# A two-network kernel whose first network computes six of its 24 tiles in pairs, with seven products in place of eight

### Which function is being tuned?

```python
def reference(x, filt_r, filt_i, w_in, w_out, w_gate, w_val, w_out2):
    # x: 4 x 3008 x 256; filters: 1505 x 256
    X = np.fft.rfft(x, axis=1)
    y = np.fft.irfft(X * (filt_r + 1j * filt_i)[None], n=3008, axis=1)
    t = y.reshape(12032, 256)
    # first network, d_ff 2048
    h = t @ w_in
    t = np.maximum(h, 0.0) ** 2 @ w_out
    # second network, d_ff 1536
    g = t @ w_gate
    return (g / (1 + np.exp(-g)) * (t @ w_val)) @ w_out2
```

### Which lines change?

Tiles 17 to 22 of the first network are computed as three pairs. In a pair the 2 x 2 blocks are: of the weights, the two halves of the 256 input channels and the two halves of the 2048 hidden columns; of the tokens, the two tiles and the two channel halves. Each of the 8 steps of a pair makes four hidden blocks (two tiles, two column halves) with seven products in place of eight, and passes intermediate sums through ScalarE and VectorE (`copy_e1`, `seed_left1`, `seed_right1`, `right_val1`). Its operands need sums of weights (`sum_h`) and of tokens (`sum_y`), which are split as well. Tile 23, the half tile, comes after the pairs. The transforms are all done by step 260. The second network's weights are loaded after the last of the seven-product steps, when the regions come free, and split from five steps into the half tile (`BREAK + 5`, two pieces in three steps), then one piece a step beside the second network's first tile.

```diff
-    STEPS = TILES * NF1
+    PAIRS1 = 3
+    FIRST = TILES - 1 - 2 * PAIRS1
+    TILES1 = list(range(FIRST)) + [TILES - 1]
+    BREAK = FIRST * NF1
+    STEPS = len(TILES1) * NF1
+    HALF1 = NF1 // 2
+    SEVENS1 = PAIRS1 * HALF1
...
-        S1_FROM, S1_EVERY = [None, 2 - FRONT1, 72, 160], [None, 1, 2, 2]
-        S2_FROM, S2_EVERY = [None, 31, 114, 202], [None, 3, 4, 4]
+        S1_FROM, S1_EVERY = [None, 2 - FRONT1, 62, 140], [None, 1, 2, 2]
+        S2_FROM, S2_EVERY = [None, 26, 104, 182], [None, 3, 3, 3]
-        M2_LOAD, M2_FROM, M2_PERIOD = 254, 266, 4
+        A1_LOAD, SUM1_AT, T1_AT, SPLIT1_AT = 222, [228, 236], 261, 265
+        RAW_AT = 243
+        M2_FROM = BREAK + 5
+        Z_AT = BREAK + 9
...
         def m2_at(n):
-            w, phase = divmod(n - M2_FROM, M2_PERIOD)
-            return w if phase == 0 and 0 <= w < M2_PIECES else None
+            i = n - M2_FROM
+            if n < STEPS:
+                return i // 3 * 2 + i % 3 if i >= 0 and i % 3 < 2 else None
+            i = n - STEPS + m2_at(STEPS - 1) + 1
+            return i if i < M2_PIECES else None
...
+            def load_m2(q):
+                sp.wait_ge(seven_done, 7 * SEVENS1)
+                sp.dma_start(m2_raw[:, q:M2_UP:CHUNKS, :], m2_weights[q:M2_UP:CHUNKS].rearrange("w p n -> p w n"))\
+                  .then_inc(m2_loaded[q], 16)
+                for w in range(M2_UP + 2 * q, M2_UP + 2 * (q + 1)):
+                    f = 2 * (w - M2_UP)
+                    sp.dma_start(m2_out_raw[:, f:f + 2, 1, :], m2_weights[w].rearrange("p (f d) -> p f d", f=2))\
+                      .then_inc(m2_loaded[q], 16)
...
+            store_z(FIRST - 1)
+            for k in range(PAIRS1 - 1):
+                store_z1(k, 1)
+                store_z1(k, 0)
+            load_z(0)
+            for q in range(CHUNKS):
+                load_m2(q)
+            store_z1(PAIRS1 - 1, 1)
+            store_z1(PAIRS1 - 1, 0)
+            store_z(FIRST)
...
+            def high_m2(i):
+                w, q = M2_ORDER[i], i // PART
+                act.wait_ge(m2_loaded[q], 16 * 3)
+                if i == 0:
+                    act.wait_ge(z_stored, 16 * (TILES - 1))
...
+            for n in range(STEPS):                       # ScalarE; VectorE's list answers to it
+                if n == BREAK:
+                    for m in range(SEVENS1):
+                        k, h = divmod(m, HALF1)
+                        if m:
+                            high_g1(m - 1, LOW_RIGHT)
+                        copy_e1(m)
+                        seed_left1(m)
+                        if m:
+                            relu1(m - 1, LOW_LEFT)
+                            high_g1(m - 1, LOW_LEFT)
+                        relu1(m, UP_LEFT)
+                        high_g1(m, UP_LEFT)
+                        relu1(m, UP_RIGHT)
+                        high_g1(m, UP_RIGHT)
+                        if k + 1 < PAIRS1:
+                            for p in {1: (0, 1), 2: (2, 3), 3: (4,), 4: (5,), 5: (6,)}.get(h, ()):
+                                high_yq(k + 1, p)
+                        relu1(m, LOW_RIGHT)
...
+                if n in (BREAK + 1, BREAK + 2):
+                    copy_z1(PAIRS1 - 1, BREAK + 2 - n)
...
+                i = m2_at(n)
+                if i is not None:
+                    high_m2(i)
...
+            def seven1(s, bank, weights, tokens, start):
+                k, f = divmod(s, HALF1)
+                product(psum[:, bank, :], w_pair1(weights, f), (yq_hi[k % 2][tokens][:, :], yq_lo(k, tokens)),
+                        start, True).then_inc(seven_done, 1)
...
             for n in range(STEPS):                       # TensorE
+                if n == BREAK:
+                    for m in range(SEVENS1):
+                        h5(m)
+                        h1(m)
+                        if m:
+                            h4(m - 1)
+                            down_both1(m - 1, UP_RIGHT)
+                        h2(m)
+                        h6(m)
+                        if m:
+                            down_both1(m - 1, LOW_RIGHT)
+                        h3(m)
+                        h7(m)
+                        down_both1(m - 1, LOW_LEFT)
+                        down_both1(m, UP_LEFT)
+                    h4(SEVENS1 - 1)
                 up1(n)
+                if BREAK <= n < BREAK + HELD:
+                    down_both1(SEVENS1 - 1, (UP_RIGHT, LOW_RIGHT, LOW_LEFT)[n - BREAK])
+                    continue
```

More of the change, by code:

```diff
@@ L132, in build @@
     CHUNKS = NF2 // PER
+    CHUNKS1 = HALF1 // PER
+    PART = M2_PIECES // CHUNKS
+    M2_ORDER = [w for q in range(CHUNKS)
+                for w in list(range(q, M2_UP, CHUNKS)) + list(range(M2_UP + 2 * q, M2_UP + 2 * (q + 1)))]
     assert x.shape[1:4] == (PGS // 2, QP, 2 * PAIR) and CH == 2 and PAIR * D == PIECE and M2_PIECES - M2_UP == NF2 // 2
@@ L214, in build @@
         w4_0, at = place(at, "w4_0", [ROWS, G0, PAIR, Q])
+        v_raw, at = place_ring(fft_region, "v_raw", 2 * PAIRS1, [P, CH, T])
+        v_low, _ = place_ring(fft_region, "v_low", 2 * PAIRS1, [P, CH, T], F32R)
+        assert at == a_out_region + PAIR * D * 4
+        h_hi, at = place(at, "h_hi", [P, 4, CHUNKS1, PIECE], F32R)
+        h_raw, _ = place(at, "h_raw", [P, 4, CHUNKS1, PIECE])
+        h_lo, at = place(at, "h_lo", [P, 4, CHUNKS1, PIECE], F32R)
+        a1_raw, end = place(at, "a1_raw", [P, CHUNKS1, 4, PIECE])
+        e1_full, end = place_ring(end, "e1_full", 2, [P, T])
+        d1_full, end = place(end, "d1_full", [P, T])
+        own = [list(range(at, at + 8 * T * 4, T * 4)) + [fft_region - 3 * T * 4, fft_region - 2 * T * 4],
+               [v_region + (half * CH + c) * RING * 4 + i * T * 4 for half in range(2) for c in range(CH)
+                for i in range(2)] + [s4_region, s4_region + T * 4]]
+        yq_hi, own_raw, own_lo = [[], []], [{}, {}], [{}, {}]
+        for k in range(2):
+            for j in range(7):
+                yq_hi[k].append(place(own[k][j], f"yq_hi{k}_{j}", [P, T], F32R)[0])
+            for i, j in enumerate((3, 5, 6)):
+                own_raw[k][j] = place(own[k][7 + i], f"yq_raw{k}_{j}", [P, T])[0]
+                own_lo[k][j] = place(own[k][7 + i], f"yq_lo{k}_{j}", [P, T], F32R)[0]
         W_IN = CH * F1 // PIECE
@@ L439, in first_group, with s4_steps @@
             return min(GROUPS, -(-T * t // GT))
-        def s4_at(n):
[L443 to L447, removed]
+        def s4_steps():
+            jobs, at = {}, 0
+            for g in range(G0, RAW_G):
+                t, last = GT * g // T, min((GT * (g + 1) - 1) // T, FIRST - 1)
+                free = NF1 * (t - 1) + 3 if t <= 7 else NF1 * (last - 2) + 3
+                for c in range(CH):
+                    at = max(at + 2, free)
+                    assert at + 1 < NF1 * t and at < RAW_AT
+                    jobs[at] = (g, c)
+            return jobs
@@ new lines, in v_spans, with raw_spans, raw_count, ring_before @@
+        def v_spans(g):
+            return [(a % RING, lo, size) for a, lo, size in v_cuts(g) if a // T in TILES1]
+        def raw_spans(g):
+            return [(a // T - FIRST, a % T, lo, size) for a, lo, size in v_cuts(g) if a // T not in TILES1]
+        def raw_count(g, c):
+            return CH * sum(len(raw_spans(h)) for h in range(G0, g)) + (c + 1) * len(raw_spans(g))
+        def ring_before(g):
+            last = max((a + size - 1) // T for a, lo, size in v_cuts(g) if a // T in TILES1)
+            return max((p for p in range(FIRST) if p < last and (last - p) % 3 == 0), default=None)
@@ L472, in m2_at, with at1, quad1, seven1_count @@
         def m2_at(n):
-            w, phase = divmod(n - M2_FROM, M2_PERIOD)
-            return w if phase == 0 and 0 <= w < M2_PIECES else None
+            i = n - M2_FROM
[3 more added lines that the diff above has]
+            return i if i < M2_PIECES else None
+        def at1(n):
+            return n if n < BREAK else n + 4 * SEVENS1
+        def quad1(s, i):
+            return BREAK + 4 * s + i
+        def seven1_count(i, s):
+            if i == 4:
+                return 7 * (s + 1) + (2 if s + 1 < SEVENS1 else 0)
+            return 7 * s - (s > 0) + ((0, 2, 4, 6, 0, 1, 5, 7)[i] if s else (0, 2, 3, 5, 0, 1, 4, 6)[i])
+        def sum1_at(n):
+            for q in range(CHUNKS1):
+                i = (n - SUM1_AT[q]) * 2
+                if 0 <= i < 8:
+                    return [(q, i), (q, i + 1)]
+            return []
+        def yq_raw(k, j):
+            own = {B11: (0, 0), B21: (0, 1), T1: (1, 0), B22: (1, 1)}
+            return v_raw[2 * k + own[j][0]][:, own[j][1], :] if j in own else own_raw[k % 2][j][:, :]
+        def yq_lo(k, j):
+            own = {B11: (0, 0), B21: (0, 1), T1: (1, 0), B22: (1, 1)}
+            return v_low[2 * k + own[j][0]][:, own[j][1], :] if j in own else own_lo[k % 2][j][:, :]
+        def source1(s, i):
+            bank = {UP_LEFT: LEFT, UP_RIGHT: RIGHT, LOW_LEFT: VAL + s % 2}
```

(107 more changed lines are left out.)

356 lines of the change are left out of this document (273 added, 83 removed).

### What did one profiled run look like?

How to read it: one execution, slowest core, us unless ns; L and a number is a source line. 1 busy time by engine, 2 the same in 40 slices (tenths; PEclk the granted TensorE clock), 3 DMA queues, 4 the chain that set the end, 5 groups by cost and what they waited for, 6 DMA issues and landing times.

```text
span 2318.0 us, 30745 instructions
## 1 busy us (share of the span) xinstructions
PE 2300.4 (99%) x10669; PEld 1905.2 (82%) x10669; DVE 1536.3 (66%) x2516; ACT 1204.0 (52%) x2259; POOL 76.7 (3%) x137
## 2 busy tenths in 40 slices
PE   9999999999999999999999999999999999999999
PEld 6788888888888888888888878888888888888887
DVE  5657755566556665555546777777777777777776
ACT  5646655555555554444444445555555555555554
POOL 3100010000000000000000000000000000000000
PEclk9999999999999999999999999999999999999999
DMA  9724332333333323001002101001011011010000
GB/s 292 201 70 130 110 106 85 95 101 104 108 88 101 106 82 115 24 24 37 24 19 74 51 0 37 13 25 37 1 37 37 1 37 37 1 37 28 10 19 19
DMA packets 88345, 146.14 MB, mean 63 GB/s; under 512 B 10092, under 2 KB 39500, under 8 KB 88192
## 3 DMA queue, kind: packets, MB, share of 16 engines
q1 hardware_dynamic: 79760, 129.88, 17.6%
q0 software_dynamic: 8432, 14.31, 2.3%
HBM read 97.49 MB, written 46.66 MB: 62 GB/s over the span
## 4 chain that ended last, share of the span: by engine, by line
PE 97%; DMA 1%; ACT 1%; issue 1%; DVE 1%; SPq 0%; POOL 0%; ACTq 0%; DVEq 0%
PE psum L1434 31%; PE psum L1436 31%; PE psum L1435 31%; PE psum L1553 2%; DMA B_here_scratch<-b_out 1%; PE psum L1455 1%; ACT turned L817 0%; PE psum L1443 0%; DMA zq_raw<-z_scratch 0%; ACT z_raw L817 0%; PE psum L1506 0%; DMA b_in<-B_here_scratch 0%; PE psum L1494 0%; DMA out<-o_plain 0%; PE psum L1484 0%
## 5 line engine op out<-in xcount | busy, mean ns | idle before, releaser
L1204 DVE SCALAR_TENSOR_TENSOR prod<-psum,act_out 128x512 f32<-128x512 f32 (+1 forms) x384 | 260.9, 679 | 465.6 <-ACT act_out L910 465.1
L910 ACT ACTIVATE act_out<-psum 128x512 f32<-128x512 f32 (+1 forms) x384 | 226.2, 589 | 516.5 <-PE psum L1436 514.7
L1434 PE MATMUL psum<-g_hi,m_hi 128*128 128x512 f32 (+1 forms) x768 | 307.1, 400 | 1.8 <-ACT z_raw L817 1.6
L1434 PE MATMUL psum<-v_hi,m_hi 128*128 128x512 f32 (+1 forms) x768 | 298.5, 389 | 0.2 <-DVE v_lo L1102 0.2
L1436 PE MATMUL psum<-g_hi,m_lo 128*128 128x512 f32 (+1 forms) x768 | 297.1, 387 | 0.0
L1436 PE MATMUL psum<-v_hi,m_lo 128*128 128x512 f32 (+1 forms) x768 | 297.1, 387 | 0.0
L1435 PE MATMUL psum<-v_lo,m_hi 128*128 128x512 f32 (+1 forms) x768 | 296.9, 387 | 0.0
L1435 PE MATMUL psum<-g_lo,m_hi 128*128 128x512 f32 (+1 forms) x768 | 295.5, 385 | 0.0
L1102 DVE TENSOR_TENSOR g_lo<-prod,g_hi 128x512 fp32r<-128x512 f32 (+1 forms) x408 | 270.3, 662 | 1.1 <-ACT g_hi L817 1.0
L817 ACT ACTIVATE g_hi<-prod 128x512 fp32r<-128x512 f32 (+1 forms) x408 | 248.5, 609 | 0.9 <-DVE prod L1238 0.9
L1434 PE MATMUL psum<-g_hi,m_out 128*128 128x512 f32 (+1 forms) x576 | 222.3, 386 | 0.4 <-DVE g_lo L1102 0.4
(11 more groups left out here) (128 smaller groups left out, 4024.1 us busy)
## 6 DMA issues: line engine op xcount, KB each, us to landing
filt_in<-filt SPq DMA_DIRECT2D x36, 512.0 KB, 3.9
z_scratch<-z_raw SPq DMA_DIRECT2D x23, 512.0 KB, 3.0
zq_raw<-z_scratch SPq DMA_DIRECT2D x44, 256.0 KB, 3.4
x_in<-x SPq DMA_DIRECT2D x48, 192.0 KB, 2.9
A_scratch<-a_out SPq DMA_DIRECT2D x48, 192.0 KB, 2.1
a_in<-A_scratch SPq DMA_DIRECT2D x36, 256.0 KB, 3.4
B_scratch<-b_out SPq DMA_DIRECT2D x36, 256.0 KB, 2.1
b_in<-B_scratch SPq DMA_DIRECT2D x96, 96.0 KB, 2.5
```

Source lines behind the costliest of these rows:

```text
L910: nc.scalar.activation(act_out[n % 2][:, 0:w], psum[:, n % 3, 0:w], ACT.Relu).then_inc(relu_done, 1)
L1204: nc.vector.scalar_tensor_tensor(out=prod[n % 2][:, 0:w], in0=psum[:, n % 3, 0:w], scalar=0.0, in1=act_out[n % 2][:, 0:w], op0=ALU.max, op ...
L1434: nc.tensor.matmul(dst, wh, vh, start=start, stop=False, skip_group_check=True)
```

### How long did it take before?

| | before |
|---|---|
| median of 3 runs | 2316.73 us |
| the profiled execution's own time | 2319.82 us |
| its span | 2318.0 us |
| PE busy | 2300.4 us, 99% |
| VectorE busy | 1536.3 us, 66% |
| ScalarE busy | 1204.0 us, 52% |
| chain that ended last: PE | 97% |
| granted TensorE clock | 0.997 |

### What happened to the run time?

Run time stayed within half a per cent, down by 0.46%.

The changed kernel takes 2304.49 us, the median of 5 runs (2303.55 to 2306.57), against 2316.73 us before: a ratio of 0.9954, 95% interval 0.9942 to 0.9966. It is faster by 0.5%, some 11 to 12 us. A second set of five runs gave 2304.15 us and a ratio of 0.995 (0.9938 to 0.9963).

What follows compares the result with a forecast made beforehand. TensorE was taken to bound the kernel, so only matmuls removed or new waits move the end: 15.6 us less 3, 7.5 and 1.5 leaves 3.6 us saved, 2313 us, with a range of 2305 to 2321.

Steps and rivals of the forecast that it cites:

- Matmuls taken away: In 24 seven-product steps of the first network, one product of three matmuls each goes: 72 matmuls, 15.6 us saved.
- The transforms keep their matmuls: The transforms' matmuls stay the same in number, so nothing was counted for them.
- Waits within the pair steps: Where the next pair's sums and splits are added, 0.3 to 0.6 us of waiting in some of 16 steps: 3 us.
- The half tile: ScalarE's first weight split waits 8 to 10 us for z stores queued behind 4.5 MB of weights; TensorE loses about 7.5.
- catching up: After the wait at the half tile, splits beside short steps cost 1.5 us more.

### Why was the prediction right at the half tile and had too little saved in all?

The change made the kernel 0.5% faster, 2304.5 us in place of 2316.7, and three things make that up. It takes away 72 matmuls of 0.2265 us, 16.3 us. It lays the transforms out more densely, and that schedule alone, put into the kernel before, was worth 4.9 us. And it gives 12 to 13 us back: 6.5 us of waiting at the half tile, 1.7 to 2.9 us of half clock behind it, 1.5 us of waiting ahead of the first pair and 2.4 us of late starts within the pair steps. That leaves 8 to 9 us of the 11 to 12 measured. The rest, 2 to 4 us, lies mainly in the second network, from which the change takes no matmul: from its first product to the end it took 1077.2 us in the profile of before, 1073.9 and 1075.0 us in the two of the changed kernel. Its cause is open.

The prediction forecast 3.6 us saved, 2313 us, with "within 0.3%" as its likeliest case (48%) and "faster by over 0.3%" at 36%; the latter came. The measured time lies at the lower edge of its range of 2305 to 2321 us: the median is 2304.5 us, and the ratio of 0.9954 makes 2306 us of the time before.

- **Matmuls taken away (15.6 us forecast).** Right, slightly small: the 0.217 us were the length of a stretch over its number of matmuls, and the stretch held short matmuls of the transforms too. In the list of single matmuls one of 512 columns starts 0.227 us after the last, which makes 16.3 us. With one pair less the kernel took 5.2 us more, 1.3 of them a longer wait at the half tile.
- **"The transforms keep their matmuls".** This is the step that failed. The statement is true, but the sum put the transforms' new places at nothing, without a reason, and that is not so. With the new starts and spacings alone the kernel before took 2310.08 us where it had taken 2315.49, a ratio of 0.9979, or 4.9 us: more than the whole saving that was forecast. About half of it are five places where TensorE no longer waits, behind four short matmuls of a transform, for the copy of a finished tile, at 0.46 us each. The row that might have warned was there: a TensorE that is 99% busy still had 1.6 us of waits for these copies, which in fact cost twice what was listed.
- **Waits within the pair steps (3 us forecast).** Near in size: the 1080 matmuls of the pairs took 2.4 us longer than a full queue would, in late starts of which none is long enough to be listed as a wait. The forecast had 0.3 to 0.6 us in some of the steps, and six places of 0.2 to 0.4 us hold most of it. TensorE's list has down products of the step before between the links of the chain; that they hide the rest of it is argued, not shown. The one long wait was at the entry, where none was forecast: 1.46 us for a token split that came one step late; with sums and splits one step earlier it was gone.
- **The half tile (7.5 us of waiting and 1.5 us of catching up forecast).** Right in place and cause, and near in size: ScalarE stood for 8.0 us at its first weight split, for two stores of z behind 4.5 MB of weights in one queue, and TensorE for 6.46 us. The last store landed about 19 us after the last product, as forecast (18 to 20 us). With the stores moved ahead of two thirds of the weights that stretch was 8 to 9 us shorter and the kernel took 2296.7 us. That the total of 9 us came out is in part luck, since the 1.5 us of catching up had another cause, which the prediction did not name: TensorE's clock fell to 0.50 while it stood, and 29 matmuls ran at 0.213 us in place of 0.12. With matmuls put into the wait the clock stayed at 1.00. The Trainium skill, page "TensorE: Matmul & The Clock Gate", section "HAM oscillation — how this bites in real kernels", says that a wait for a DMA can make TensorE start cold again; here the trace agrees, with a granted clock of 0.50.
- **What is not the change's, or only in part.** The profile of before has two stretches at half clock, at 64 to 71 us and at 1334 to 1340 us, that the profile of after has not. The second stands behind a wait for a load in the second network that was 3.26 us long in one profile and 1.62 us in the other. With the token sum that needs this load made one step later, the kernel before took 4.1 us less, so the wait and its half clock are worth that much in it. The first comes and goes between executions of the same instructions; the second wait was 2.7 us or less in all six profiles with pairs and with the sum in its old place, so a part of it may be the change's. The two spans, 13.9 us apart, overstate the change, and the ratio of the times, 0.9954, is the figure to go by.

Taken together: 4.9 us of schedule that was not counted and 0.7 us of matmuls carry the forecast of 3.6 us to 9.2; the wait at the entry and the late starts, 3.9 us where 3 were forecast, and the half tile, 8.2 to 9.4 us where 9 were, make 8 to 9 of it. What is missing to the 11 to 12 measured is mainly the second network's, with its cause open.

### What carries over to other kernels?

A store whose landing frees a buffer must be asked for before a large load that has time: the order in one queue moved 8 us here, and a second queue gave only 3 of them. When an engine is 99% busy, a saving of 0.7% in its work is about as large as the sum of its small waits, so price moved work by how often its places made that engine wait, not by its amount alone. Compare the length of a stretch with the number of matmuls in it, too: late starts that no list of waits had were 2.4 us in the pair steps, and a listed wait of 0.23 us cost 0.46. And look for the long waits at the edges of a new stretch: both of them, 1.5 and 6.5 us, stood there.

### What did the runs show of the hardware that was not expected?

- A wait of TensorE can cost more than its length. After 6.46 us of standing still the granted clock was 0.50 for 6 us of work; after 3.04 us (stores on another queue) it was 0.60 over 4 us; after 1.46 or 1.62 us it did not fall. Between those lengths the runs leave it open: at the same place in the second network it was 1.00 over the 4 us behind a wait of 2.71 us (the changed kernel's second profile) and 0.61 over the 4 us behind one of 2.83 us (the new schedule alone).
- With 28 added matmuls in the wait the clock did not fall, at 2303.3 us no slower than without them.
- A half clock also stands at the start of the first network in some executions of the same instructions. From 65 to 73 us, the changed kernel first, then the kernel with the added matmuls, which differs only after 1210 us:

```profile
65.00:73.00 8.00, 6.12 (x29) 4.61 (x29) 4.65 (x8) 3.87 (x7) 0.27 (x1) 1.00 1.10 267
```
```profile
65.00:73.00 8.00, 7.83 (x26) 6.27 (x26) 2.18 (x3) 1.88 (x3) 0.38 (x1) 0.50 1.03 271
```

TensorE waited 0.89 us for a load just ahead of it in the first and 1.94 us in the second; what decides it was not tried.

- Two queues of different engines share the DMA engines: two stores of 0.5 MB asked for through GpSimd's queue during a load of 4.5 MB landed after 7.7 us, against 9.6 us behind it in one queue and 2.8 us alone, and pieces of the load landed later (a median of 11.7 us in place of 8.1).
